# Routed expert products on TensorE: one copy per slot parity, the weight-ring half indexed by a register

### What does this kernel compute?

```python
# attention: 2 batches, 8 heads, 768 positions, head size 64 -> x is 1536 x 512
# experts: w1 is 8 x 512 x 1024, w2 is 8 x 1024 x 512
for e in range(E):
    for k in range(2):
        mask = top2[:, k] == e
        h = np.maximum(x[mask] @ w1[e], 0.0)
        out[mask] += top2_w[mask, k, None] * (h @ w2[e])
# dense: w_in is 512 x 2048, w_out is 2048 x 512
h = x @ w_in
g = h * (1.0 / (1.0 + np.exp(-h)))
return g @ w_out
```

### What does the change do?

`up` and `down` take the ring's half either as a Python constant or as a register value; in the second case they index with a dynamic slice of length 1. The two copies of the slot's products, each under a branch on e % 2, become one that is given `e % 2`.

```diff
+            def at(ring):
+                return ring if isinstance(ring, int) else ds(ring, 1)
...
                     for c in range(DC):
-                        w_hi_c = w1_v2[:, ring, 0, c, f * P:(f + 1) * P]
+                        w_hi_c = w1_v2[:, at(ring), 0, c, f * P:(f + 1) * P]
                         pe.matmul(h, w_hi_c, xT[parity][:, c, :], start=(c == 0), stop=False)
                         pe.matmul(h, w_hi_c, xT[parity][:, DC + c, :], start=False, stop=False)
-                        last = pe.matmul(h, w1_v2[:, ring, 1, c, f * P:(f + 1) * P], xT[parity][:, c, :], start=False,
+                        last = pe.matmul(h, w1_v2[:, at(ring), 1, c, f * P:(f + 1) * P], xT[parity][:, c, :], start=False,
                                          stop=(c == DC - 1))
...
-                    w_hi_f = w2_v2[:, ring, 0, f, :]
-                    w_lo_f = w2_v2[:, ring, 1, f, :]
+                    w_hi_f = w2_v2[:, at(ring), 0, f, :]
+                    w_lo_f = w2_v2[:, at(ring), 1, f, :]
...
-                    for r in range(2):
-                        with pe.If(e % 2 == r):
-                            up(s, parity, r, h_done, h_lo_ready, False)
+                    up(s, parity, e % 2, h_done, h_lo_ready, False)
...
-                for r in range(2):
-                    with pe.If(e % 2 == r):
-                        down(s, parity, r, y_done, h_lo_ready)
+                down(s, parity, e % 2, y_done, h_lo_ready)
```

### What does the profiler show before the change?

One profiled execution on the slowest core, in us unless ns is written; L12 is line 12 of the kernel. 1 busy time (PEld: TensorE's weight loads), 2 busy tenths in 40 slices (PEclk: granted clock), 3 DMA queues, 4 the chain that ended last, 5 costly groups with the idle time before them and its releaser, 6 DMA issues.

```text
span 753.0 us, 21855 instructions
## 1 busy us (share of the span) xinstructions
PE 696.6 (93%) x7980; PEld 512.9 (68%) x7981; DVE 504.1 (67%) x941; ACT 315.2 (42%) x547; POOL 161.4 (21%) x208
## 2 busy tenths in 40 slices
PE   6988897848799999999999999889999999999998
PEld 5665665737487677766777677577757776777665
DVE  8789888898777857576685778577476733333332
ACT  3666677861442513433341544523543542221221
POOL 2468676402211011201111110332122000000000
PEclk9799997859989999999999999999999999999999
DMA  9943200735856565637465564554232100000001
GB/s 211 243 99 102 44 29 30 253 127 156 213 153 195 173 203 160 202 92 254 113 179 183 170 192 146 190 173 96 57 84 67 32 15 2 29 28 28 23 20 43
DMA packets 105905, 90.48 MB, mean 120 GB/s; under 512 B 79616, under 2 KB 79616, under 8 KB 105856
## 3 DMA queue, kind: packets, MB, share of 16 engines
q1 hardware_dynamic: 57776, 59.51, 25.6%
q10 hardware_dynamic: 43888, 16.67, 9.7%
q0 software_dynamic: 4192, 13.64, 6.3%
HBM read 65.16 MB, written 15.47 MB: 107 GB/s over the span
## 4 chain that ended last, share of the span: by engine, by line
PE 60%; DVE 17%; issue 7%; ACT 6%; SPq 3%; DMA 2%; ACTq 2%; POOL 2%; DVEq 2%; POOLq 0%
PE SO_ps L876 5%; PE SO_ps L877 5%; PE SO_ps L878 5%; PE S_ps L876 4%; PE S_ps L878 4%; PE O_ps L893 4%; PE S_ps L877 4%; PE O_ps L892 4%; PE O_ps L891 4%; PE PT_ps L891 4%; PE PT_ps L893 4%; PE PT_ps L892 4%; DVE w_abs L1435 3%; SPq L447 2%; ACT w_ring L1062 2%
## 5 line engine op out<-in xcount | busy, mean ns | idle before, releaser
L876 PE MATMUL SO_ps<-xT,w_ring 128*128 128x128 f16 x832 | 143.2, 221 | 9.8 <-issue 4.8
L876 PE MATMUL S_ps<-xT,w_ring 128*128 128x128 f16 x832 | 140.8, 219 | 4.6 <-ACT xT L1162 1.3
L877 PE MATMUL SO_ps<-xT,w_ring 128*128 128x128 f16 x832 | 143.1, 221 | 0.0
L878 PE MATMUL SO_ps<-xT,w_ring 128*128 128x128 f16 x832 | 143.1, 221 | 0.0
L878 PE MATMUL S_ps<-xT,w_ring 128*128 128x128 f16 x832 | 140.8, 219 | 0.0
L877 PE MATMUL S_ps<-xT,w_ring 128*128 128x128 f16 x832 | 140.8, 219 | 0.0
L1062 ACT ACTIVATE w_ring<-stages,w_scale 128x1024 f32 (+1 forms) x80 | 85.7, 1137 | 82.3 <-DVE w_scale L1455 47.7
L1470 DVE SCALAR_TENSOR_TENSOR w_ring<-stages,w_scale,w_ring 128x1024 f32 (+1 forms) x80 | 97.7, 1280 | 26.3 <-ACT w_ring L1062 23.0
L876 PEld LDWEIGHTS SO_ps<-xT,w_ring 128*128 128x128 f16 x832 | 82.3, 99 | 15.6 <-issue 11.7
L876 PEld LDWEIGHTS S_ps<-xT,w_ring 128*128 128x128 f16 x832 | 81.4, 98 | 8.9 <-issue 5.4
L877 PEld LDWEIGHTS SO_ps<-xT,w_ring 128*128 128x128 f16 x832 | 82.3, 99 | 1.6
(11 more groups left out here) (343 smaller groups left out, 1217.3 us busy)
## 6 DMA issues: line engine op xcount, KB each, us to landing
stages<-in_moe_w SPq DMA_DIRECT2D x14, 2048.0 KB, 9.1
y_sorted<-y_sb ACTq DMA_DIRECT2D x28, 256.0 KB
stages<-in_moe_w SPq DMA_DIRECT2D x8, 512.0 KB, 3.5
stages<-in_moe_w_in SPq DMA_DIRECT2D x2, 2048.0 KB, 8.1
stages<-in_moe_w_out SPq DMA_DIRECT2D x2, 2048.0 KB, 9.1
x2T<-in_q SPq DMA_DIRECT2D x16, 192.0 KB, 3.3
x2T<-in_k SPq DMA_DIRECT2D x16, 192.0 KB, 3.8
stages<-in_v SPq DMA_DIRECT2D x16, 192.0 KB, 3.8
```

The source lines that it names most:

```text
L876: pe.matmul(h, w_hi_c, xT[parity][:, c, :], start=(c == 0), stop=False)
L877: pe.matmul(h, w_hi_c, xT[parity][:, DC + c, :], start=False, stop=False)
L878: last = pe.matmul(h, w1_v2[:, ring, 1, c, f * P:(f + 1) * P], xT[parity][:, c, :], start=False, stop=(c == DC - 1))
```

### How long did it take before?

| what | value |
|---|---|
| time, median of 3 runs | 764.98 us (755.46 to 767.33) |
| the profiled execution: time, span | 754.76 us, 753.0 us |
| mean granted clock of TensorE, share of full speed | 0.964 |
| TensorE busy (PE) | 696.6 us, 93%, 7980 matmuls |
| its weight loads (PEld) | 512.9 us, 68%, 7981 loads |
| VectorE, ScalarE busy | 504.1 us (67%), 315.2 us (42%) |
| L876 matmuls into SO_ps, into S_ps | 832 and 832, 143.2 and 140.8 us |
| L891 matmuls into O_ps, into PT_ps | 208 and 208, 78.8 and 78.9 us |

### What happened to the run time?

New time over old: 1.0805, so slower.

| | before | after |
|---|---|---|
| time, median | 760.73 us (4 runs, 755.46 to 767.33) | 816.3 us (4 runs, 816.22 to 817.17) |
| span of the profiled execution | 753.0 us | 814.6 us |

The ratio of after to before is 1.0805, 95% interval 1.0774 to 1.0835: slower by 8%. The program has a slower state in some executions, and the ratio is of the fast runs alone, so it lies above 816.3 / 760.73 = 1.073. The prediction was 858 us with a range of 805 to 925, so the direction and the range held, and the middle was 42 us too high.

What follows compares the result with a forecast made beforehand. The prediction took TensorE to bound the routed slots. It added 93 us of exposed register instructions in the upward passes to the time before the change, with downward products adding nothing, and forecast 858 us, range 805 to 925.

Steps and rivals of the forecast that it cites:

- what bounds the kernel: Routed slots, 230 to 510 us: TensorE sets the pace, busy 39.74 and 40.00 us of two 40 us stretches.
- the constant part of an address isn't folded into the instruction: TensorE's queue in upward passes: one register instruction expected for each of the 96 small products, 46 ns as on ScalarE.
- large products hide it: Downward passes: a 512-column product hides the 46 ns register instruction in its 215 ns, so no time is added.
- 36 ns on each of 2592 products, 93 us: 27 upward passes of 96 products of 128 columns: each taken to expose 36 ns of register work, 93 us.
- the prediction's lower bound: Upward products: if the static pair needs only half of its 55 ns, 19 ns more each, 49 us.
- 64 of 96 are paid, at most 79 us: Upward passes: if hi's address is shared by its two products, only 64 register instructions cost time, at most 79 us.
- The base: Whole kernel before the change: 764.98 us, the median of three runs, to which the 93 us were added.
- strongest rival: Downward products: the queue runs far enough ahead to hide register work; about 763 us; chance 0.06 for within 2%.
- what comes back: Branches around the two copies in routed slots: they cost nearly nothing, so removing them returns at most 2 us.

### Why was the prediction right, and what made its middle too high?

**The main cause.** With the ring's half in a register, TensorE's own queue runs a register instruction for each new weight address, and those mostly begin 124 ns apart (0.129 us in the mean of a pass). An upward pass has 64 of them for 96 products of 128 columns, which started 55 ns apart before. So three products, two of them with an instruction in front, take 0.25 us in place of 0.165. The 27 upward passes take 55.8 us more: 36.5 in the 14 that write the tile SO_ps and come right behind the start of a turn of the loop, 19.2 in the 13 that write S_ps. The spans differ by 61.6 us. Three runs bear this out. With the downward products back under branches the kernel still took 815.82 us. With 8 instructions for each pass in place of 64, every weight load still by a register address (it leaves out the other weight tiles), it took 749.28 us. With 96 in place of 64 (and three more at the start of each pass), it took 936.81 us.

**Right: what bounds the kernel.** The prediction said that TensorE sets the pace in the routed slots and that nothing there could absorb added time. The sums of the passes carry over to the span, 61.8 of 61.6 us.

**Right: the constant part of an address isn't folded into the instruction.** The prediction inferred this from the queues of ScalarE and VectorE, which ran one register instruction for nearly each indexed operation (48 of 46 ns on ScalarE). TensorE's took 46 ns, too, and there are 1728, 64 for each upward pass; only where all 12 products of a block were given one address did they fall to 8 for each pass.

**Right: large products hide it.** The prediction put 46 ns inside the 215 ns of a 512-column product. With the downward products alone by a register the kernel took 753.59 us, ratio 0.9943 to before.

**Mis-sized: 36 ns on each of 2592 products, 93 us.** The upward passes gained 55.8 us, 21.5 ns per product, so nearly the prediction's lower bound (19 ns, 49 us). Two things are in that term. First, the high part's address is worked out once for its two products. The prediction named this case (64 of 96 are paid, at most 79 us) and did not choose it: the trace has 64 instructions for each pass. Second, the price of an instruction isn't 46 ns on top of the products. The instructions start 124 ns apart, and the products between them cost nothing more. That the two ways agree here is luck: with two instructions in three products, 0.165 + 2 x 0.046 is 0.257 us, and two pitches are 0.25. They part with an instruction for every product, where 46 ns each would have given about 856 us and the kernel took 936.81. So the 79 us of the case that wasn't chosen were nearly the right size without a head start: an upward pass behind the loop's start gained 2.78 us (8.08 against 5.30), and 27 of them would be 75 us. Two things take that to 55.8: the head start below, 13 times 1.3 us, and one pass of the kernel before that had itself lasted 2.6 us longer than the others.

**The base was too high as well.** The prediction added its 93 us to 764.98 us, the median of the three runs it had, while the profiled execution took 754.76. So of the 42 us by which the middle was too high, 10 lie in the base; the other 32 are 93 in place of the spans' 61.6 us. There the upward passes are 37 us too high, and the steps between passes, which the sum left out, take 6 us back.

**Named only as all or nothing: a head start in every second upward pass.** The prediction's strongest rival was that the queue runs so far ahead during the downward products that the register work is hidden, for about 763 us in all. It does run ahead, but by 1.3 us only, where a pass has 8.1 us of register work, and only before every second pass. The passes into SO_ps last 8.1 us, those into S_ps 6.8, with the same instructions. The timelines of the changed kernel, near the start of a pass into S_ps and late in the same pass:

```profile
352.80 0.22 PE L879 MATMUL S_ps<-xT,w_ring 128*128 128x128 f16 x1
352.86 0.22 PE L880 MATMUL S_ps<-xT,w_ring 128*128 128x128 f16 x1
352.91 0.22 PE L881 MATMUL S_ps<-xT,w_ring 128*128 128x128 f16 x1
352.97 0.22 PE L879 MATMUL S_ps<-xT,w_ring 128*128 128x128 f16 x1
...
358.06 0.23 PE L879 MATMUL S_ps<-xT,w_ring 128*128 128x128 f16 x1
358.12 0.22 PE L880 MATMUL S_ps<-xT,w_ring 128*128 128x128 f16 x1
358.18 0.23 PE L881 MATMUL S_ps<-xT,w_ring 128*128 128x128 f16 x1
358.30 0.23 PE L879 MATMUL S_ps<-xT,w_ring 128*128 128x128 f16 x1
```

It begins at the old 0.17 us for three and ends at 0.24. During the downward pass in front of it the queue works ahead: the trace has its first register instruction for this pass at 350.98 us, 1.3 us before the first product's weight load at 352.25. The passes into SO_ps come right behind the loop's end, where the same queue runs the branch of the loop and the loads of the table (about 0.3 us each), and use the head start up: their first register instruction is at 338.57 us, the first weight load at 338.72. This reading is from the trace; no run moved the table's loads.

**Missed: 10.4 us in the steps into the downward passes.** Most took 0.06 us and they take 0.47. An upward pass that is paced by the queue ends with nothing queued behind it, so the register and semaphore instructions at its end are seen: behind the pass that ends at 346.78 us, four of them start between 346.84 and 347.13, and the first downward product starts at 347.28. The prediction had counted the ends of the passes only as a saving.

**Too small: what comes back.** The prediction gave at most 2 us for the branches. In the steady slots that holds. But the kernel before lost more at the start of the routed part. Its row of waits for TensorE from 180 to 230 us, and its busy times there (us, then TensorE's matmuls, its weight loads, VectorE, ScalarE and GpSimd, granted clock, DMA):

```profile
PE SO_ps L876 <- issue: 4.2, 1, 4.2
```

```profile
201.70:204.80 3.10, 0.33 (x2) 0.00 (x0) 2.90 (x1) 0.69 (x1) 0.00 (x0) 1.00 1.19 219
204.80:206.20 1.40, 0.00 (x0) 0.00 (x0) 0.69 (x5) 0.07 (x1) 0.36 (x1) 0.52 0.43 153
206.30:211.60 5.30, 5.30 (x51) 5.30 (x52) 3.86 (x6) 4.10 (x4) 1.19 (x2) 0.50 0.17 53
```

It stood idle for 4.2 us, the granted clock fell to 0.50 (the 1.2 GHz level), and the pass behind it lasted 7.87 us in place of 5.3. In the changed kernel the step at this place is 0.40 us and the clock stays at 1.00 from 180 us on:

```profile
180.00:230.00 50.00, 48.89 (x467) 33.83 (x468) 37.38 (x50) 18.30 (x22) 9.26 (x13) 1.00 0.62 191
```

That gives back 4.2 + 2.6 us, and a step of 1.45 us at 191 us that is 0.22 in the changed kernel gives 1.2 more: 8.0 us, inside the 61.6. The kernel with 8 register instructions for each pass doesn't have these stalls either (5.31 us for that pass). Its steps into downward passes take 3.6 us more than in the kernel before, and its profiled span is 6.1 us shorter.

The trace of the kernel before names the instruction that the stall goes back to, the branch around a copy of the downward product (line 913). All records of that line's branches, then the one that starts at 198.0 us; and, for comparison, all of the same branch in the kernel that has them back around the downward products alone:

```profile
L913 PEldq COMPARE_BRANCH  x56: 63/138/4517, 184.5 to 472.2; - x56
L913 PEldq COMPARE_BRANCH  x1: 4517/4517/4517, 198.0 to 198.0; - x1
```

```profile
L914 PEldq COMPARE_BRANCH  x56: 63/144/359, 188.3 to 534.5; - x56
```

One lasted 4.52 us, one at 186.2 us, ahead of the step of 1.45 us, lasted 3.41, and the other 54 at most 0.21. Only behind the long one could TensorE's queue begin the loop's end with the loads of the table, which took it from 202.6 to 206.2 us; in a steady slot that work runs beneath the downward products (226.1 to 229.9 us, with products until 229.7). So the branches did cost something: not in the steady slots, from which the prediction read their price, but in the first two downward passes of the routed part. Blocks of instructions are loaded meanwhile: within the 4.52 us one of 8 KB starts at 199.5 us and one of 16 KB at 200.0. The Trainium skill, "Runtime: NRT & Kernel Launch", section "Instruction fetch mechanics", says that a taken branch to a page that isn't loaded waits for a DMA. The trace agrees in the place; it doesn't show it in the size, since the 16 KB were in after 1.05 us. With the copies back around the downward products alone the longest of these branches took 0.36 us, and so it did with those around the upward products alone. So one pair of copies doesn't bring the stall, and why both together do stays open.

### What carries over to other kernels?

Before an index moves into a register, count the distinct addresses that each queue will have to work out and set them, at a pitch of about 124 to 129 ns here, against the spacing of the instructions they belong to. Products of 512 columns (215 ns) carry them for nothing; products of 128 columns (55 ns) do not, and two copies under a branch, hidden in the steady slots, are the cheaper form here, even with the 8.0 us that they lost at the start of the routed part. And look at the number of matmuls in a stretch, not at its busy share, to see a pace that has dropped.

### What did the runs show of the hardware that was not expected?

- A register instruction of 46 ns holds TensorE's queue for more than itself: the next mostly starts 124 ns after it, with one or with two products between. The run that added 945 instructions to the queue, 864 of them of this kind, took 128 ns more for each.
- Weight loads by a register address run as fast as by a constant one: three products in 0.17 us with 8 address computations for each pass.
- Products that take the same address from one expression share its register instruction: 64, not 96, for each pass.
- A single branch in TensorE's queue lasted 4.52 us, where the same line's others take 0.06 to 0.21 us (and one 3.41).
- VectorE's register instructions are longer than ScalarE's for the same line. In the kernel before:

```profile
L382 ACTq FUSED_REGOPS  x69: 46/46/46, 189.5 to 484.0; - x69
L382 DVEq FUSED_REGOPS  x42: 57/64/65, 194.0 to 494.8; - x42
```

The shortest are 57 and 46 ns, a ratio of 1.24; the medians are 64 and 46, a ratio of 1.39. The Trainium skill, "Advanced Engine Details and Errata", section "Clock Domains", gives VectorE's sequencer 0.96 GHz and the others 1.2, a ratio of 1.25. The shortest agree with it, the medians don't, so it can be a part of the difference only.
